# Attention pairs in another order: minus key products one pair later, numerators behind q's projection

**Profiler page.** How to read it: one execution, slowest core, us unless ns; L and a number is a source line. 1 busy time by engine, 2 the same in 40 slices (tenths; PEclk the granted TensorE clock), 3 DMA queues, 4 the chain that set the end, 5 groups by cost and what they waited for, 6 DMA issues and landing times.

```text
span 958.1 us, 14653 instructions
## 1 busy us (share of the span) xinstructions
PE 953.4 (100%) x5796; PEld 892.4 (93%) x5796; DVE 561.3 (59%) x581; ACT 453.1 (47%) x618; POOL 91.9 (10%) x68
## 2 busy tenths in 40 slices
PE   9999999999999999999999999999999999999998
PEld 9999999998999999999999999999999999999997
DVE  5888889867787544355435486756644344433232
ACT  5666688765445433234423365453633234333332
POOL 2222287710000000000000000000000000000000
PEclk9999999999999999999999999999999999999999
DMA  5222233373676755363536137575777363555411
GB/s 176 82 82 79 73 81 82 123 316 115 263 259 254 292 222 223 141 240 132 233 139 246 67 153 276 223 271 218 287 286 290 139 238 133 234 201 227 165 45 66
DMA packets 46035, 176.57 MB, mean 184 GB/s; under 512 B 23456, under 2 KB 24096, under 8 KB 33696
## 3 DMA queue, kind: packets, MB, share of 16 engines
q1 hardware_dynamic: 45840, 175.65, 49.6%
q10 hardware_dynamic: 144, 0.20, 0.1%
HBM read 124.98 MB, written 50.86 MB: 184 GB/s over the span
## 4 chain that ended last, share of the span: by engine, by line
PE 99%; DVE 0%; ACT 0%; issue 0%; ACTq 0%; POOL 0%; POOLq 0%
PE out_ps L1220 42%; PE up_ps L1193 37%; PE qn_ps L1162 6%; PE kv_ps L1135 6%; PE proj_ps L1065 5%; PE qn_ps L1151 2%; PE kv_ps L1138 1%; PE qn_ps L1272 0%; PE kv_ps L1119 0%; DVE g_lo L931 0%; PE proj_ps L1101 0%; DVE row_max L793 0%; DVE u L796 0%; ACT k_phi L540 0%; DVE h_up L958 0%
## 5 line engine op out<-in xcount | busy, mean ns | idle before, releaser
L1220 PE MATMUL out_ps<-g_hi,d_ring 128*128 128x512 f32 (+1 forms) x1536 | 378.2, 336 | 0.1
L1193 PE MATMUL up_ps<-xo_hi,w_ring 128*128 128x384 f32 x1344 | 359.1, 336 | 0.0
L1220 PEld LDWEIGHTS out_ps<-g_hi,d_ring 128*128 128x128 f32 x1536 | 268.5, 189 | 30.3 <-DVE g_lo L931 0.4
L1220 PE MATMUL out_ps<-g_lo,d_ring 128*128 128x512 f32 (+1 forms) x768 | 257.9, 336 | 0.0
L1193 PEld LDWEIGHTS up_ps<-xo_hi,w_ring 128*128 128x128 f32 x1344 | 245.1, 188 | 1.7 <-issue 1.3
L1193 PE MATMUL up_ps<-xo_lo,w_ring 128*128 128x384 f32 x672 | 225.3, 335 | 0.0
L1220 PEld LDWEIGHTS out_ps<-g_lo,d_ring 128*128 128x128 f32 x768 | 145.4, 189 | 15.2
L637 ACT ACTIVATE taps<-up_ps 128x384 f32<-128x384 f32 x144 | 69.7, 484 | 120.0 <-PE up_ps L1193 119.8
L1193 PEld LDWEIGHTS up_ps<-xo_lo,w_ring 128*128 128x128 f32 x672 | 126.1, 188 | 0.1
L958 DVE TENSOR_TENSOR h_up<-taps,up_ps 128x384 f32<-128x384 f32 x48 | 26.6, 554 | 163.8 <-PE up_ps L1193 163.8
L931 DVE TENSOR_TENSOR g_lo<-t_up,g_hi 128x1536 fp32r<-128x1536 f32 x48 | 84.4, 1759 | 50.9 <-ACT g_hi L630 50.9
(11 more groups left out here) (100 smaller groups left out, 943.5 us busy)
## 6 DMA issues: line engine op xcount, KB each, us to landing
w_ring<-up_split SPq DMA_DIRECT2D x32, 1792.0 KB, 7.6
d_ring<-down_split SPq DMA_DIRECT2D x32, 1024.0 KB, 9.4
up_split<-w_ring SPq DMA_DIRECT2D x16, 1792.0 KB, 6.7
down_split<-d_ring SPq DMA_DIRECT2D x16, 1024.0 KB, 8.8
qk_raw<-qk SPq DMA_DIRECT2D x31, 320.0 KB, 3.0
w_raw<-w_up SPq DMA_DIRECT2D x16, 512.0 KB, 8.6
d_raw<-w_down SPq DMA_DIRECT2D x16, 512.0 KB, 6.8
v_ones<-v SPq DMA_DIRECT2D x16, 320.0 KB, 3.6
```

The source lines that it names most:

```text
L1193: last = nc.tensor.matmul(up_ps[:, bank, 0:HALF], w_ring[:, q % RING, s, cols], o[:, b, k, :], start=(first and m == 0), stop=(m == 5), sk ...
L1220: last = nc.tensor.matmul(out_ps[:, at:at + piece.stop - piece.start], d_ring[:, q % RING, s, r, cols], g[:, q % 2, r, piece], start=(i == ...
```

**Old kernel.**

| | before |
|---|---|
| time, median of 3 runs | 959.55 us (959.49 to 959.75) |
| the profiled execution's own time | 959.9 us, span 958.1 us |
| TensorE busy | 953.4 us, 100% of the span |
| VectorE busy | 561.3 us, 59% |
| ScalarE busy | 453.1 us, 47% |
| GpSimd busy | 91.9 us, 10% |
| granted TensorE clock | 1.00 in every stretch looked at |

**Computes.**

```python
def phi(x):                                   # x: 4 x 8 heads, 576 rows, 64 columns
    proj = np.einsum('bhsd,df->bhsf', x, w_phi)                    # 128 features
    proj = proj - np.max(np.abs(proj), axis=-1, keepdims=True)
    return np.concatenate([np.exp(proj), np.exp(-proj)], axis=-1)
q_p, k_p = (phi(q), phi(k))
kv = np.einsum('bhsf,bhsd->bhfd', k_p, v)
z = np.sum(k_p, axis=2)
num = np.einsum('bhsf,bhfd->bhsd', q_p, kv)
den = np.einsum('bhsf,bhf->bhs', q_p, z)[..., None] + 1e-06
attn = num / den                              # then as 2304 tokens x 512
# two layers follow: x @ w_in (512 x 2048), an elementwise function, @ w_out (2048 x 512)
```

**Patch.** In the steady pairs TensorE's order was: project k, second transposes, numerators 0, numerators 1, project q, key products plus, key products minus, first transposes. It becomes: project k, second transposes, key products minus (of the pair before), project q, numerators 1, numerators 0, key products plus, first transposes. VectorE takes the keys' maxima in two parts, the first one behind two of the five projected tiles, and copies the key-value product out in the next pair. ScalarE copies numerators out in the new order; the loads of queries and values change places, and the first load of `w_down` waits for the numerators of the last pair but one. The second and the last pair have orders of their own.

```diff
--- before.py
+++ after.py
@@ -201,6 +201,8 @@
         qk_hi_act = sem("qk_hi_act")
         qk_lo_ok = sem("qk_lo_ok")
         proj_ok = sem("proj_ok")
+        half_proj_ok = sem("half_proj_ok")
+        half_max_ok = sem("half_max_ok")
         max_ok = sem("max_ok")
         u_ok = sem("u_ok")
         k_phi_ok = sem("k_phi_ok")
@@ -338,6 +340,7 @@
 
                 if q == 0:
                     sp.wait_ge(qk_lo_ok, 2 * n_pairs - 1)
+                    sp.wait_ge(num_ok, 2 * last_pair)
                 else:
                     sp.wait_ge(d_lo_ok, st.tile(q))
                 sp.dma_start(d_raw[:, :, :].rearrange("p a b -> p (a b)"), w_down[st.tile(q), :, :]
@@ -385,8 +388,8 @@
             load_raw_up(1)
             with sp.Fori(2, n_pairs) as p:
                 load_qk(p, 0)
+                load_qk(p, 1)
                 load_v(p - 1)
-                load_qk(p, 1)
             load_raw_up(2)
             load_v(last_pair)
 
@@ -553,7 +556,7 @@
 
                 if used(p):
                     act.wait_ge(xT_ok, p)
-                act.wait_ge(num_ok, 2 * p + h + 1)
+                act.wait_ge(num_ok, 2 * p + 2 - h if used(p) else h + 1)
                 rows = rows_of(h)
                 nc.scalar.activation(halves(num[rows, :]), nums(h)[rows, :, :], ACT.Copy).then_inc(den_ok, 1)
                 nc.scalar.activation(halves(den[rows, :]), nums(h)[rows_of(1 - h), :, :], ACT.Copy,
@@ -656,8 +659,8 @@
                                      ACT.Copy).then_inc(out_act, 1)
 
             def pair(p, prepare=0):
+                split_hi(p + 1, 0)
                 q_features(p - 1, 1)
-                split_hi(p + 1, 0)
                 if prepare == 1:
                     xo_split(0, B11)
                     xo_split(0, B21)
@@ -672,9 +675,13 @@
                     w_split(prepare - 4, 0)
                     w_split(prepare - 4, 1)
                 k_features(p)
-                keep_num(p - 1, 0)
-                keep_num(p - 1, 1)
                 split_hi(p + 1, 1)
+                if used(p - 1):
+                    keep_num(p - 1, 1)
+                    keep_num(p - 1, 0)
+                else:
+                    keep_num(0, 0)
+                    keep_num(0, 1)
                 q_features(p, 0)
 
             act.wait_ge(warm_zero, 1)
@@ -693,8 +700,8 @@
                 pair(p, p - X_PREP)
             q_features(last_pair - 1, 1)
             k_features(last_pair)
+            keep_num(last_pair - 1, 1)
             keep_num(last_pair - 1, 0)
-            keep_num(last_pair - 1, 1)
             w_split(2, 0)
             w_split(2, 1)
             tap(0, 0)
@@ -816,6 +823,20 @@
                                         row_max[:, w, :].unsqueeze(2).to_broadcast([P, groups, feat]),
                                         ALU.subtract).then_inc(u_ok, 1)
 
+            def subtract_key_max(p):
+
+                proj = groups_of(proj_ps)
+                for some, ready, n, done in ((slice(0, tiles), half_proj_ok, p, half_max_ok),
+                                             (slice(tiles, groups), proj_ok, 2 * p + 1, max_ok)):
+                    dve.wait_ge(ready, n)
+                    nc.vector.tensor_reduce(row_max[:, 0, some], proj[:, some, :], AX_X, ALU.max, apply_absolute_value=True
+                                            ).then_inc(done, 1)
+                dve.wait_ge(half_max_ok, p)
+                dve.wait_ge(max_ok, 2 * p + 1)
+                dve.wait_ge(qT_ok, 2 * p)
+                nc.vector.tensor_tensor(u[:, :, :], proj, row_max[:, 0, :].unsqueeze(2).to_broadcast([P, groups, feat]),
+                                        ALU.subtract).then_inc(u_ok, 1)
+
             def invert(p, half):
 
                 dve.wait_ge(den_ok, 4 * (p + 1))
@@ -855,14 +876,15 @@
                 keep_kv(0)
 
             def pair(p, final=False):
-                subtract_max(p, 0)
+                subtract_key_max(p)
                 if used(p - 1):
+                    keep_kv(p - 1)
+                    invert(p - 2, 1)
                     normalise(p - 2)
                 subtract_max(p, 1)
                 invert(p - 1, 0)
-                keep_kv(p)
-                if not final:
-                    invert(p - 1, 1)
+                if final:
+                    keep_kv(p)
 
             def x_sums(x, piece):
 
@@ -1073,8 +1095,10 @@
                 of = proj_ps
                 for t in range(tiles):
                     cols = slice(t * P, (t + 1) * P)
-                    product(of[:, t * 2 * feat:(t + 1) * 2 * feat],
-                            [(qk_hi[:, w, cols], qk_lo[:, w, cols], w_bd_hi[:, 0:2 * feat], w_bd_lo[:, 0:2 * feat])])
+                    last = product(of[:, t * 2 * feat:(t + 1) * 2 * feat],
+                                   [(qk_hi[:, w, cols], qk_lo[:, w, cols], w_bd_hi[:, 0:2 * feat], w_bd_lo[:, 0:2 * feat])])
+                    if w == 0 and t == tiles // 2 - 1:
+                        last.then_inc(half_proj_ok, 1)
                 last = product(of[:, tiles * 2 * feat:groups * feat],
                                [(qk_hi[:, w, full:seq_cols], qk_lo[:, w, full:seq_cols],
                                  w_bd_hi[:, 2 * feat:3 * feat], w_bd_lo[:, 2 * feat:3 * feat])])
@@ -1144,7 +1168,7 @@
                 if h == 0:
                     pe.wait_ge(u_ok, 2 * (p + 1))
                     if used(p):
-                        pe.wait_ge(den_ok, 4 * p)
+                        pe.wait_ge(den_ok, 4 * p - 2 if used(p - 1) else 4)
                 else:
                     pe.wait_ge(qT_phi_ok, 2 * p + 1)
                 for t, group in enumerate((*range(h, 2 * tiles, 2), *(() if h else (2 * tiles,)))):
@@ -1154,8 +1178,7 @@
             def numerators(p, h):
 
                 pe.wait_ge(qT_phi_ok, 2 * p + 2 if h else 2 * p + 1)
-                if h == 0:
-                    pe.wait_ge(kv_sb_ok, 2 * (p + 1))
+                pe.wait_ge(kv_sb_ok, 2 * (p + 1))
                 for half in range(2):
                     at = h * seq + half * n_half
                     for sign in range(2):
@@ -1169,15 +1192,27 @@
                 first_key_values()
                 transpose_q(0, 0)
 
+            def second_pair():
+                project(1, 0)
+                transpose_q(0, 1)
+                numerators(0, 0)
+                project(1, 1)
+                numerators(0, 1)
+                key_values(1, 0)
+                transpose_q(1, 0)
+
             def pair(p, final=False):
+
                 project(p, 0)
                 transpose_q(p - 1, 1)
+                key_values(p - 1, 1)
+                project(p, 1)
+                numerators(p - 1, 1)
                 numerators(p - 1, 0)
-                numerators(p - 1, 1)
-                project(p, 1)
                 key_values(p, 0)
-                key_values(p, 1)
-                if not final:
+                if final:
+                    key_values(p, 1)
+                else:
                     transpose_q(p, 0)
 
             def wait_low(x, k):
@@ -1273,7 +1308,8 @@
             pe.wait_ge(pads_ok, 4)
             pe.wait_ge(ident_ok, 2)
             first_pair()
-            with pe.Fori(1, last_pair) as p:
+            second_pair()
+            with pe.Fori(2, last_pair) as p:
                 pair(p)
             pair(last_pair, final=True)
 
```

**Estimate beforehand.** The prediction took TensorE, busy for all 12.36 us of a pair, as the bound. It summed 959.55 + 2.8 (queries' projection) + 0.4 (second pair) - 1.0 (hand-overs) = 961.8 us, range 958.4 to 964.4 us.

**Effect.** Slower: a run takes 0.87% more time than it did.

The changed kernel takes 967.9 us (967.36 to 968.4) against 959.52 us of the kernel before beside it: 1.0087 times as long, 95% interval 1.0069 to 1.0104. It is 8.4 us slower.

The account below looks back on a forecast made before the run.

Parts of the forecast that it names:

- TensorE bounds the attention, and no product goes away: In the attention pairs: TensorE is busy for all 12.36 us of a pair, and no product is added or removed.
- The queries' projection waits about 0.2 us in each of 14 pairs, 2.8 us: At the projection of q: TensorE waits for VectorE's subtraction of the keys' maxima, 2.6 us plus 0.1 us against 2.48 us.
- The second pair costs 0.4 us once, as only half of the numerators lie between its projections: Between the second pair's two projections: one half of the numerators stands there, costing some 0.4 us once.
- The order gives back 1 us in hand-overs between kinds of product: On TensorE, where one kind of product follows another: the new order saves 1 us at most.
- The strongest way to a faster kernel: Nothing waits at q's projection and TensorE stalls 0.13 us less a pair: about 957.4 us; chance of over 0.2% faster 0.14.
- The later weight load of the down projection finds slack: At the load of the down projection's weights: loading later costs nothing.
- The later storing of numerators finds slack: At the storing of the numerators: storing them later costs nothing.

**Why the prediction was wrong.**

The main cause of the 8.4 us is a collision of GpSimd with VectorE, not the sequence of TensorE's products. The change puts the copy of the key-value product and a reciprocal ahead of the normalisation, which the queries' maxima follow as before, and it moves ScalarE's split of the next queries, and with it GpSimd's subtraction, onto that normalisation. In the seven early pairs, the third to the ninth, the normalisation takes 2.03 us instead of 1.02 us before and 0.76 us alone; the queries' maxima and ScalarE's copies of the numerators start late, and TensorE's first transposes wait for both. With ScalarE's split alone put back behind the numerators the kernel took 963.66 us, which also takes away a wait of 0.37 us in the second pair; with GpSimd's instruction cut to a tenth of its columns and no order changed, 963.5 us. That is 4.1 to 4.3 us of the loss when each run is measured against the kernel before beside it.

Point by point:

- **TensorE bounds the attention, and no product goes away: right.** Both kernels have 5796 products, and the pair took 12.36 us before.
- **The queries' projection waits about 0.2 us in each of 14 pairs, 2.8 us: right, in place and size.** The twelfth and thirteenth pairs, which have no other wait, take 12.58 us, 0.22 us more than before. With the keys' subtraction also cut from 1.36 to 0.69 us they and the early pairs took 12.36 us, and the kernel 960.87 us, 2.8 us below the run with only the split put back. The cut also eases VectorE's queue by 0.67 us, but in that run the queries' subtraction was already 1.0 us early.
- **The second pair costs 0.4 us once, as only half of the numerators lie between its projections: right in place, and the sum too small.** Its stretch between the projections is 4.41 us, and 3.97 us with the short subtraction; as the queries' projection behind the wait then takes 1.72 instead of 1.91 us, 0.25 us of it are left. The same pair loses another 0.37 us at its first transposes, which was not in the forecast.
- **The order gives back 1 us in hand-overs between kinds of product: wrong.** It gives back nothing in sum: with the waits gone the pair takes 12.36 us, as before the change. The queries' projection falls from 1.91 to 1.78 us and the key products from 4.07 to 3.94 us, each up to the start of what follows, and the numerators grow from 3.67 to 3.93 us. The 1 us had no row behind it and was taken at its upper bound. The strongest way to a faster kernel, which rested on 0.13 us a pair of this, falls with it; its 957.4 us did not come out of its own terms either, as 0.13 us in 14 pairs makes 957.7 us.
- **The later weight load of the down projection finds slack: right.** From the layers' first product to the end both kernels take 759.6 us.
- **The later storing of numerators finds slack: this is the step that failed, together with what was not in the sum.** It was put at nothing without a row. Only one of VectorE's two meetings with TensorE was costed, that at the queries' projection. The second, between queries' maxima and first transposes, was not. With the split put back the queries' subtraction ended 1.0 us ahead of the transposes in an early pair; the collision took 1.27 us (2.03 - 0.76), and from the end of the subtraction to the transposes 0.13 us pass where TensorE waits. The transposes then start 12.45 us into the pair instead of 12.12 us, and their stretch takes 0.60 instead of 0.47 us, so the pair grew from 12.58 to 13.06 us, in seven pairs by 3.5 us. The second wait at the same place, of TensorE for ScalarE's numerator copy, has the same source, since that copy waits for the normalisation. In the second pair the later storing costs by itself: ScalarE's split stands ahead of its copies, and the transposes wait for the last copy. That is the 0.37 us; the pair fell from 10.96 to 10.59 us with the split put back.

The sum as measured is therefore, in the trace of the attention: 14 x 0.22 = 3.1 us and 0.25 us for the keys' subtraction, 3.5 us for the collision, 0.37 us for the later storing in the second pair, and 0.3 us in the eleventh pair of waiting for GpSimd's low parts, 7.5 us of the 7.58 us. The forecast of 961.8 us lacked the collision and the second pair's later storing, and credited 1 us that was not there.

On what happened between the two engines, the Trainium skill, SBUF — State Buffer, section "Who interferes with whom", says that a VectorE instruction with two SBUF inputs contends with a GpSimd instruction that reads SBUF, that the port pair which they share is an exclusive lock, and that the order of issue decides which one blocks. The traces agree both ways round: GpSimd first by 0.13 us, and the normalisation took 2.03 us instead of 0.76, ending 0.62 us after GpSimd; the normalisation first by 0.25 us, and GpSimd's subtraction took 1.89 us instead of 1.54, with the keys' maxima taken in one part.

**What to carry to other kernels.**

Where a change puts a shared engine's work elsewhere, follow that engine through the whole loop and compare its finish with every instruction that waits for it, not only at the place where the new wait is expected; here the forecast wait cost 0.22 us a pair and the overlooked one 0.48 us. Take durations of VectorE instructions with two SBUF inputs from rows in which GpSimd is idle and from rows in which it is not, and look where the change moves GpSimd: 0.76 us and 2.03 us are the same instruction. Where an engine's products already follow one another without a gap, ask which gap a new order could close: here it closed none, and the pair took 12.36 us in both orders once nothing waited.

**What the runs showed of the hardware that was not expected.**

In this kernel a slower step removed a collision and so hid its own price: with the keys' maxima in one part, the stretch between the projections grew by about 0.5 us in nearly every pair, and yet the early pairs stayed at 13.06 us, since the normalisation then started just ahead of GpSimd's subtraction and took 0.76 us.

Between the reciprocal and the normalisation that reads its result VectorE stands still for 0.42 us in each pair where they follow directly. In the kernel before, the keys' maxima and subtraction lay between the two, and the normalisation had no such idle time ahead of it.
